# A mixer stage: separate PSUM banks for the second token tile of its first chunk, and twenty unread TensorE products around its start

**Profiler page.** How to read it: one execution, slowest core, us unless ns; L and a number is a source line. 1 busy time by engine, 2 the same in 40 slices (tenths; PEclk the granted TensorE clock), 3 DMA queues, 4 the chain that set the end, 5 groups by cost and what they waited for, 6 DMA issues and landing times.

```text
span 1087.8 us, 17615 instructions
## 1 busy us (share of the span) xinstructions
PE 992.3 (91%) x5658; PEld 779.8 (72%) x5659; DVE 458.9 (42%) x1167; ACT 317.4 (29%) x798; POOL 340.8 (31%) x493
## 2 busy tenths in 40 slices
PE   5999999993209999999999996999999999999998
PEld 3666666662107888888888875988888888888887
DVE  5667676764334444544544443532212112212111
ACT  3766667671132232222310003621111110111110
POOL 4855555530365575464730003420001001000000
PEclk9999999996559999999999997999999999999999
DMA  6655444454394565454631336001002002001001
GB/s 159 141 131 128 117 126 120 119 180 143 123 310 148 149 204 163 123 168 138 187 96 40 119 111 220 5 30 29 1 1 78 1 1 78 1 1 39 1 1 39
DMA packets 114513, 107.85 MB, mean 99 GB/s; under 512 B 64958, under 2 KB 75494, under 8 KB 114446
## 3 DMA queue, kind: packets, MB, share of 16 engines
q1 hardware_dynamic: 93102, 63.61, 20.1%
q10 hardware_dynamic: 18432, 33.56, 10.5%
q0 software_dynamic: 2912, 9.81, 2.7%
HBM read 78.19 MB, written 23.52 MB: 94 GB/s over the span
## 4 chain that ended last, share of the span: by engine, by line
PE 68%; POOL 2%; DMA 1%; DVE 1%; issue 1%; ACT 0%; POOLq 0%
PE ps_hm L1235 19%; PE ps_ym L1251 14%; PE ps_h L933 13%; PE ps_y L948 13%; PE ps_z L1251 4%; PE ps_t L969 2%; PE ps_z L954 2%; POOL xs_dram L645 2%; PE ps_x L917 1%; PE ps_ut L1221 1%; PE ps_u L1212 0%; DMA xs_dram<-x_rows,slot_tok 0%; DMA xs<-xs_dram 0%; DMA x<-ys_dram,slot_flat 0%; DVE x L1117 0%
## 5 line engine op out<-in xcount | busy, mean ns | idle before, releaser
L1135 DVE SCALAR_TENSOR_TENSOR hT_lo<-ps_hm,hT_hi 128x512 fp32r<-128x512 f32 (+1 forms) x80 | 51.0, 638 | 254.4 <-ACT hT_hi L1190 254.4
L1190 ACT ACTIVATE hT_hi<-ps_hm 128x512 fp32r<-128x512 f32 (+1 forms) x80 | 44.4, 556 | 299.8 <-PE ps_hm L1235 299.7
L1235 PE MATMUL ps_hm<-uT_hi,wa_hi 128*128 128x512 f32 (+1 forms) x320 | 120.6, 377 | 1.4 <-DVE uT_lo L1109 1.4
L1235 PE MATMUL ps_hm<-uT_hi,wa_lo 128*128 128x512 f32 (+1 forms) x320 | 119.8, 374 | 0.0
L1235 PE MATMUL ps_hm<-uT_lo,wa_hi 128*128 128x512 f32 (+1 forms) x320 | 119.6, 374 | 0.0
L1057 POOL DMA_INDIRECT x<-ys_dram,slot_flat x18 | 17.2, 956 | 293.6 <-DMA out_y<-x 184.7
L933 PE MATMUL ps_h<-xwa_hi,xT_hi 128*128 x200 | 90.5, 453 | 4.3 <-issue 4.3
L746 POOL TENSOR_TENSOR xwa_lo<-xw_raw,xwa_hi 128x512 fp32r<-128x512 f32 x56 | 71.6, 1291 | 55.8 <-ACT xwa_hi L787 55.4
L1251 PE MATMUL ps_ym<-wb_lo,hT_hi 128*128 128x512 f32 x224 | 87.7, 392 | 0.0
L1251 PE MATMUL ps_ym<-wb_hi,hT_lo 128*128 128x512 f32 x224 | 87.5, 390 | 0.0
L1251 PE MATMUL ps_ym<-wb_hi,hT_hi 128*128 128x512 f32 x224 | 87.4, 390 | 0.0
(11 more groups left out here) (197 smaller groups left out, 1894.1 us busy)
## 6 DMA issues: line engine op xcount, KB each, us to landing
xw_raw<-in_w ACTq DMA_DIRECT2D x128, 256.0 KB, 3.1
cum_bc<-cum_dram SPq DMA_DIRECT2D x32, 288.0 KB, 3.8
xs_dram<-zero SPq DMA_DIRECT2D x1, 6900.0 KB, 23.2
xs<-xs_dram SPq DMA_DIRECT2D x25, 276.0 KB, 3.9
ys_dram<-ys SPq DMA_DIRECT2D x25, 256.0 KB, 2.3
x_rows<-x_pair SPq DMA_DIRECT2D x16, 320.0 KB, 3.2
out_y<-x SPq DMA_DIRECT2D x18, 256.0 KB, 2.1
q_raw<-in_q SPq DMA_DIRECT2D x32, 128.0 KB, 3.1
```

The costliest lines, as they stand in the source:

```text
L1135: nc.vector.scalar_tensor_tensor(hT_lo[g % RING][:, 0:w], ps_h[g % 2][:, 0:w], 0.0, hT_hi[g % RING][:, 0:w], ALU.max, ALU.subtract).then_i ...
L1190: nc.scalar.activation(hT_hi[g % RING][:, 0:w], ps_h[g % 2][:, 0:w], ACT.Relu).then_inc(h_hi_done, 1)
L1235: ins = nc.tensor.matmul(ps_h[g % 2][:, 0:w], wp[:, c, P * m:P * (m + 1)], up[:, c, 0:w], start=(j == 0), stop=(j == len(products) - 1))
```

**Timings so far.**

| what | value |
|---|---|
| median of three runs | 1090.25 us (1089.16 to 1095.3) |
| profiled execution, its own time | 1089.59 us |
| its span in the trace | 1087.8 us |
| mean granted TensorE clock | 0.959 of full |
| PE busy (TensorE matmul) | 992.3 us (91%) |
| DVE busy (VectorE) | 458.9 us (42%) |
| ACT busy (ScalarE) | 317.4 us (29%) |
| POOL busy (GpSimd) | 340.8 us (31%) |

**Task.**

```python
def _moe2_ref(x, U, V, w_ch1, w_ch2):          # x is 4 x 576 x 512, U 576 x 32, V 32 x 576
    xt = x.transpose(0, 2, 1)
    h = xt @ U @ V
    u = x + h.transpose(0, 2, 1)
    ch = np.maximum(u @ w_ch1, 0.0) @ w_ch2    # w_ch1 512 x 2048, w_ch2 2048 x 512
    return (u + ch).astype(np.float32)

def reference(...):
    x = _attn_ref(...)                         # then rearranged to 4 x 576 x 512
    x = _moe_ref(x, ...)                       # one expert per token
    return _moe2_ref(x, ...)
```

**Change tried.** For tile 1 the mixing product and the transposes go to the two `hidden` banks `ps_h[0]` and `ps_h[1]`, which hold nothing at that time. So `mix(1)` no longer waits for the addition of tile 0 (`m_done`), nor `turn(1)` for its split (`uT_done`). Beside this, TensorE gets 8 products of 128x128 by 128x128 (float32, identity by identity, into a bank that nobody reads before it is overwritten) before `mix(0)`, 6 after `mix(1)` and 6 after `turn(1)`.

```diff
+    def mixed(k):
+        return ps_h[0] if k == 1 else ps_u
+    def turned(k):
+        return ps_h[1] if k == 1 else ps_t
...
-            nc.vector.tensor_tensor(x[n][t][:, :], x[n][t][:, :], ps_u[:, :], ALU.add).then_inc(m_done, 1)
+            nc.vector.tensor_tensor(x[n][t][:, :], x[n][t][:, :], mixed(k)[:, :], ALU.add).then_inc(m_done, 1)
...
-            nc.vector.tensor_tensor(uT_lo[n][:, :, cols], ps_t[:, :].rearrange("p (c s) -> p c s", c=DC),
+            nc.vector.tensor_tensor(uT_lo[n][:, :, cols], turned(k)[:, :].rearrange("p (c s) -> p c s", c=DC),
...
-            nc.scalar.copy(uT_hi[n][:, :, P * t:P * (t + 1)], ps_t[:, :].rearrange("p (c s) -> p c s", c=DC)).then_inc(uT_hi_done, 1)
+            nc.scalar.copy(uT_hi[n][:, :, P * t:P * (t + 1)], turned(k)[:, :].rearrange("p (c s) -> p c s", c=DC)).then_inc(uT_hi_done, 1)
...
-                    if k:
+                    if k >= CHUNKS[0]:
                         pe.wait_ge(m_done, k)
...
-                ins = nc.tensor.matmul(ps_u[:, :], v[:, col:col + P], z[b][:, :], start=(j == 0), stop=last)
+                ins = nc.tensor.matmul(mixed(k)[:, :], v[:, col:col + P], z[b][:, :], start=(j == 0), stop=last)
...
-            if k:
+            if k >= CHUNKS[0]:
                 pe.wait_ge(uT_done, k)
             for c in range(DC):
-                ins = nc.tensor.transpose(ps_t[:, P * c:P * (c + 1)], ...)
+                ins = nc.tensor.transpose(turned(k)[:, P * c:P * (c + 1)], ...)
...
+        def keep_running(n):
+            for j in range(n):
+                nc.tensor.matmul(ps_y[2][:, 0:P], ident, ident, start=True, stop=True)
+
+        keep_running(8)
         mix(0)
         mix(1)
+        keep_running(6)
         turn(0)
         turn(1)
+        keep_running(6)
         for g in range(STEPS + LAG):
```

More of the change, by code:

```diff
@@ L1217, in turn @@
             pe.wait_ge(m_done, k + 1)
-            if k:
+            if k >= CHUNKS[0]:
                 pe.wait_ge(uT_done, k)
             for c in range(DC):
-                ins = nc.tensor.transpose(ps_t[:, P * c:P * (c + 1)], x[n][t][:, :].rearrange("s (p c) -> s c p", c=DC)[:, c, :], ident)
+                ins = nc.tensor.transpose(turned(k)[:, P * c:P * (c + 1)], x[n][t][:, :].rearrange("s (p c) -> s c p", c=DC)[:, c, :], ident)
             ins.then_inc(uT_ps, 1)
```

**Effect.** Change in run time: -0.37%.

With the change the kernel takes 1087.62 us (median, 1085.66 to 1088.49); the kernel before took 1090.94 us in runs beside it (1089.16 to 1095.3). The ratio is 0.9963 with a 95% interval of 0.9952 to 0.9975: a gain of 0.25 to 0.48%. The profiled execution took 1086.37 us, its span is 1084.5 us and its mean granted clock 0.965 (1087.8 us and 0.959 before).

The account below looks back on a forecast made before the run. The prediction took a chain from tile 0's gathered rows to the first hidden product as the bound, with TensorE nearly idle. Waits 2.2, first step 1.2 and second step 0.3 sum to 3.7 us; less friction, 1086.8 us, range 1084.6 to 1090.0.

Parts of the forecast that it names:

- The term for the waits (2.2 us): Before the first hidden product: tile 1 with own banks waits only for its rows; split ends about 670.6, not 672.83 us.
- some 1 us of gain is left if the clock falls: Whole change: the fallback gain if TensorE's clock drops despite the unread products, in place of 3.7 us less friction.
- The first step at full clock (1.2 us): Mixer's first step, 12 products in 2.73 us: gives back about 1.2 us if unread products keep the clock up.
- The second step (0.3 us): Mixer's second step: only some 0.3 us to gain, as the third starts just behind ScalarE and VectorE weight preparation.
- the products fit the gaps: Unread products before the first hidden product: 0.26 us each, 2.1 us for eight, 1.6 for six; fit at full clock.
- the clock would hold: Expert stage to mixer's first steps: condition that unread products keep up the clock, otherwise 0.50 from about 664 until near 677 us.
- The way to a slower kernel: Clock at half anyway; sixes, 3.2 us each, precede transposes and first hidden product, adding more than banks save: 1091.5 us.

**Why the forecast held, and where its shares were wrong.**

**The main cause.** The change gains mainly because TensorE's granted clock no longer falls to half between the expert stage and the mixer's first steps; that is worth 2.1 to 2.4 us. Tile 1's separate banks are worth 0.9 to 1.1 us. Four kernels show it, one profile of each, by the time from the start of the last `ps_z` product, which ends the expert stage's work on TensorE, to the mixer's fourth step (from there to the end all take 407.0 to 407.1 us):

| | clock falls to half | clock stays full | difference |
|---|---|---|---|
| shared banks | 19.87 us (kernel before) | 17.49 us (28 unread products, none in the way) | 2.38 us |
| separate banks | 18.75 us (no unread products) | 16.63 us (the change) | 2.12 us |
| difference | 1.12 us | 0.86 us | 3.24 us in all |

The timed runs agree within their intervals: the banks alone gave a ratio of 0.9986 (0.9975 to 0.9997), the products alone, well placed, 0.9979 (0.9970 to 0.9989), the whole change 0.9963 (0.9952 to 0.9975). Their mean granted clocks show that the traces are no exceptions: 0.964 or 0.965 in all eleven executions of the change and 0.963 to 0.965 with the products alone, well placed, against 0.956 to 0.961 in 54 executions of the kernel before and 0.956 to 0.959 with the banks alone. A short fall in some executions of the change can't be ruled out by this, since the kernel without the last six products, whose clock was at half for 3.4 us in its profile, also shows 0.964.

**The total was right.** The forecast was 1086.8 us, a gain of 0.3%; 1087.62 us was measured, 3.3 us below the kernel before. The sum of 3.7 us (waits, first step and second step) was 0.5 us above the 3.24 us of the traces.

**The term for the waits (2.2 us) was right in size and wrong in what it was put down to.** The forecast said that tile 1, freed from the shared banks, lets the first hidden product start 2.2 us sooner; it started 2.02 us sooner. But those 2.2 us held transposes at full clock, and they were called the gain of the banks. With the clock kept full and the banks shared the first hidden product already starts 1.15 us sooner. In that kernel the mixing bank `ps_u` holds up nothing: the addition of tile 1 waits for its rows, 7.06 us after the last `ps_z` product and 7.12 in the change. What is left for the banks is the wait of the second transposes for the bank `ps_ut`; they start 0.90 us later than in the change. With the banks alone the first hidden product starts 1.81 us sooner, and over a third of that is lost again: the clock came back hardly sooner (16.0 us after the last `ps_z` product, 16.1 before), so 26 hidden products and not 18 ran at the slow spacing (0.21 us against 0.12), and 1.12 us were left. That is in line with the forecast's remark that some 1 us of gain is left if the clock falls.

**The first step at full clock (1.2 us) was right.** It took 2.73 us before and 1.52 us after, 1.21 us less.

**The second step (0.3 us) was too much.** At full clock TensorE reached the third step sooner than its weights: it stands idle for 0.39 us until VectorE has split `wa_lo`. From the first to the third step's start 4.76 us became 3.48, so beside the first step's 1.21 us only 0.07 us were won. Here the engine that got faster was stopped by the next chain, ScalarE's rounding and VectorE's split.

**That the products fit the gaps was right, but their price was put too high.** I took 0.26 us for each; twelve in a row took 2.60 us, 0.22 each. The six behind the second transposes end about 0.27 us before the first hidden product starts, and cost nothing; with twelve the start came 0.84 us later.

**That the clock would hold was an open "if" in the forecast, and it held.** In the kernel before, the clock had fallen at about 663.3 us (the forecast read 664), after TensorE had run nothing since 661.96, and came back at about 677.0 us, 4.1 us after the hidden products began without a pause. The Trainium skill says the same in kind, in "TensorE: Matmul & The Clock Gate", section "What's actually happening": the gate follows how busy TensorE has been of late, and the point of the switch differs between runs. The traces agree with the first part: with the middle and last groups of six left out the clock fell as the first transposes started, after 2.43 us without work; with only the last six left out it fell behind the second ones (0.67 between 671 and 673 us, after TensorE had been busy 1.03 of the 2 us before). The last six were worth 1.05 us. The second part agrees in kind: with the twenty products beside shared banks the mean granted clock was 0.958 to 0.964 from one execution to the next, though the moments of the switch are known for one only. From kernel to kernel, with one profile of each, the hidden products had run for 5.7 us when the clock came back with the banks alone, for 4.1 us in the kernel before, and for 2.9 us with the last six left out; why these differ stays open.

**The way to a slower kernel was real; it was seen with the shared banks.** The forecast named products at half speed in front of the transposes and of the first hidden product as the way to lose, at 3.2 us for six. With the shared banks and the products at the places of the change the profile shows just that: a gap of 2.80 us, the clock at half, six products that put the first transposes off from 668.60 to 671.16 us (2.56 us), the last six another 0.8 us. The hidden products began 3.41 us later and the fourth step 2.34 us later, since the clock was back 0.4 us after they began. The timed ratio of that kernel, 0.9998 (0.9984 to 1.0012), does not show as much, because its executions differ: seven of twelve had a mean granted clock of 0.958 or 0.961, as in the profile, and took 1091.04 to 1094.25 us; five had 0.963 or 0.964 and took 1088.91 to 1091.73 us, about as much as the kernel before. In the change the separate banks pull the two mixing products together, so that the six end at about 666.0 us, ahead of the rows at 666.37 and of the transposes at 667.11. So the banks also make room for the products where they stand.

**What to carry to other kernels.**

Where TensorE has to wait a few microseconds for a DMA between two dense stages, look at the granted clock of the stage behind the gap, not only at the gap. Small unread products can hold the clock up, but look at each gap of the handover: here one gap of 1.40 us left open gave 1.05 us back, while gaps of 1.08 and 0.80 us did no harm. Put them only where TensorE would stand still anyway, since work that is ready waits behind them: six misplaced at half clock put transposes off by 2.56 us, and six too many cost 0.8 us.

**What the runs showed of the hardware that I had not expected.**

- The clock fell in a gap that looked harmless. Between the second transposes and the first hidden product, with the last six left out, TensorE was idle for 1.40 us, and the clock fell 0.9 us into it. In the change it held through idle stretches of 1.08 and 0.80 us.
- Starting dense work sooner did not bring the clock back sooner. With the banks alone the hidden products started 1.81 us sooner, counted from the last `ps_z` product, and the clock came back 16.0 us after it, in the kernel before 16.1 us. The stretch at half clock lasted 13.7 us in both profiles.
- A float32 product of 128x128 by 128x128 took 0.22 us at full clock in a row of twelve. Six of them took 671.16 - 668.60 = 2.56 us at half clock, 0.43 each, so they cost twice as much just when the clock has fallen.
